# Routing table of a two-layer mixture of experts: one-hot products in exact bfloat16 parts

### Which function is being tuned?

```python
def _attn_ref(q, k, v, a_re, a_im):          # B, H, S, D = 4, 8, 768, 48: a scan over S with a complex decay
    ...

def _moe2_ref(x, modality_id, w_gate, modality_bias, w1, w2):   # N, D, E, F = 3072, 384, 8, 1024
    logits = x @ w_gate + modality_bias[modality_id]
    e_idx = np.argmax(logits, axis=1)
    probs = ...                               # softmax over the experts
    gate_w = probs[np.arange(N), e_idx]
    for e in range(E):
        mask = e_idx == e
        h = np.maximum(x[mask] @ w1[e], 0.0)
        out[mask] = gate_w[mask, None] * (h @ w2[e])

def reference(**kwargs):
    x = _attn_ref(...)                        # reshaped to [3072, 384]
    x = _moe_ref(x, ...)                      # as _moe2_ref, with no modality and no bias
    return _moe2_ref(x, ...)
```

### What was edited?

The token's code (modality times 4096 plus token) is split into a high part (by 256, plus a mark of 64 that tells a used cell) and a low part, and the gate into three parts of which each is exact in bfloat16. `slot_hot` becomes the one-hot times these five parts, in bfloat16, made by one VectorE product; the plain copy is dropped from the matmul, whose output has 160 columns in place of 96. `row_hot` becomes bfloat16 too. `lists` puts the parts together again. The codes are split once a layer, and VectorE's hooks are spread over three slots (values and one-hots at slot 3, order at slot 4 in the second turns; gates at 23, one-hots at 24, order at 25 in the second layer's first).

```diff
@@ -745,6 +745,9 @@
                     if m == counted_in:
                         route.gates(dve, 1, 0, route.spans[0])
                         route.spread(dve, 1, True, 0, *spare)
+                        make_code()
+                        route.codes_split(dve)
+                        route.values(dve, 1)
                     if m == N - 1:
                         route.lists(dve, 1, table, 0, cells, ready)
                         route.order(dve, table, 0)
@@ -758,7 +761,6 @@
                         route.prepare(dve, nc.vector)
                         route.choose(dve, 0, route.spans[0], None, False)
                     if m == N - 2:
-                        make_code()
                         route.hots(dve, 1)
                 copy_x(N - 1, 1)
 
...
@@ -939,13 +941,17 @@
 
     BIG = 4096.0
     CHUNK = 8
+    NS = 32
+    PARTS = 5
+    LOW = 256
+    MARK = 64
 
...
@@ -964,8 +970,14 @@
-        self.row_hots, self.slot_hots = hot_tiles
-        self.sums = t_.sb("sums", [P, 2, 3 * NS])
+        self.row_hots, self.slot_hots, self.slot_ones = hot_tiles
+        self.sums = t_.sb("sums", [P, 2, PARTS * NS])
...
@@ -1029,7 +1041,7 @@
         cols = self.spans[turn - 1]
         hots_before = len(self.chunks(self.spans[0])) if turn > 1 else 0
         row_hot, slot_hot = self.row_hots[turn - 1], self.slot_hots[turn - 1]
-        pe.wait_ge(self.scaled, 2 * turn)
+        pe.wait_ge(self.scaled, turn)
         for n in range(cols):
             if n % self.CHUNK == 0:
                 pe.wait_ge(self.hot, hots_before + n // self.CHUNK + 1)
@@ -1139,22 +1151,45 @@
                                                ALU.arith_shift_right))
         self.then(dve, nc.vector.tensor_copy(self.part[:, :, 0:T], self.part_i[:, :, 0:T]))
 
+    def codes_split(self, dve):
+
+        nc = self.nc
+        high, low = self.value[:, :, 0], self.value[:, :, 1]
+        self.then(dve, nc.vector.tensor_copy(self.token_i[:], self.token[:]))
+        nc.vector.tensor_scalar(self.split_i[:, 0], self.token_i[:], self.LOW.bit_length() - 1, None,
+                                ALU.arith_shift_right)
+        self.then(dve, nc.vector.tensor_scalar(self.split_i[:, 1], self.token_i[:], self.LOW - 1, None,
+                                               ALU.bitwise_and))
+        nc.vector.tensor_copy(low, self.split_i[:, 1])
+        self.then(dve, nc.vector.tensor_copy(high, self.split_i[:, 0]))
+        self.then(dve, nc.vector.tensor_scalar(high, high, float(self.MARK), None, ALU.add))
+
+    def values(self, dve, turn):
+
+        nc, cols = self.nc, self.spans[turn - 1]
+        value = [self.value[:, 0:cols, i] for i in range(self.PARTS)]
+        gate, short, left = self.gate[:, 0:cols], self.short[:, 0:cols], self.left[:, 0:cols]
+        self.then(dve, nc.vector.tensor_copy(short, gate))
+        self.then(dve, nc.vector.tensor_copy(value[2], short))
+        self.then(dve, nc.vector.tensor_tensor(left, gate, value[2], ALU.subtract))
+        self.then(dve, nc.vector.tensor_copy(short, left))
+        self.then(dve, nc.vector.tensor_copy(value[3], short))
+        self.then(dve, nc.vector.tensor_tensor(value[4], left, value[3], ALU.subtract))
+
     def hots(self, dve, turn):
 
-        nc, NS, cols = self.nc, self.NS, self.spans[turn - 1]
-        row_hot, slot_hot = self.row_hots[turn - 1], self.slot_hots[turn - 1]
+        nc, NS, cols, PARTS = self.nc, self.NS, self.spans[turn - 1], self.PARTS
+        row_hot, slot_hot, slot_one = (hot[turn - 1] for hot in (self.row_hots, self.slot_hots, self.slot_ones))
         if turn > 1:
             dve.wait_ge(self.tabled, turn - 1)
-        nc.vector.tensor_tensor(slot_hot[:, 0:cols, 0],
+        nc.vector.tensor_tensor(slot_one[:, 0:cols],
                                 self.const["row"][:, 0:NS].unsqueeze(1).to_broadcast([P, cols, NS]),
                                 self.part[:, 1, 0:cols].unsqueeze(2).to_broadcast([P, cols, NS]), ALU.is_equal)\
             .then_inc(self.slotted, 1)
         dve.wait_ge(self.slotted, turn)
-        nc.vector.tensor_tensor(slot_hot[:, 0:cols, 2], slot_hot[:, 0:cols, 0],
-                                self.gate[:, 0:cols].unsqueeze(2).to_broadcast([P, cols, NS]), ALU.mult)\
-            .then_inc(self.scaled, 1)
-        nc.vector.tensor_tensor(slot_hot[:, 0:cols, 1], slot_hot[:, 0:cols, 0],
-                                self.token[:, 0:cols].unsqueeze(2).to_broadcast([P, cols, NS]), ALU.mult)\
+        nc.vector.tensor_tensor(slot_hot[:, 0:cols],
+                                slot_one[:, 0:cols].unsqueeze(2).to_broadcast([P, cols, PARTS, NS]),
+                                self.value[:, 0:cols].unsqueeze(3).to_broadcast([P, cols, PARTS, NS]), ALU.mult)\
             .then_inc(self.scaled, 1)
         for a in self.chunks(cols):
             b = min(a + self.CHUNK, cols)
@@ -1241,12 +1276,16 @@
             self.then(dve, nc.vector.tensor_copy(sums, cells))
         else:
             self.then(dve, nc.vector.tensor_tensor(sums, self.sums[:, 0], cells, ALU.add))
-        self.then(dve, nc.vector.tensor_copy(self.code_i[:], sums[:, NS:NS + NSLOT]))
+        high, low, *gates = (sums[:, i * NS:i * NS + NSLOT] for i in range(self.PARTS))
+        nc.vector.tensor_tensor(table["gate"][:], gates[0], gates[1], ALU.add)
+        self.then(dve, nc.vector.scalar_tensor_tensor(out=self.code[:], in0=high, scalar=float(self.LOW), in1=low,
+                                                      op0=ALU.mult, op1=ALU.add))
+        nc.vector.tensor_tensor(table["gate"][:], table["gate"][:], gates[2], ALU.add)
+        self.then(dve, nc.vector.tensor_copy(self.code_i[:], self.code[:]))
+        nc.vector.tensor_scalar(table["void"][:], self.code[:], float(self.LOW * self.MARK), self.BIG,
+                                ALU.is_lt, ALU.mult)
         self.then(dve, nc.vector.tensor_scalar(table["of"][:], self.code_i[:], int(self.BIG) - 1, None,
                                                ALU.bitwise_and))
-        self.then(dve, nc.vector.tensor_copy(table["gate"][:], sums[:, 2 * NS:2 * NS + NSLOT]))
-        self.then(dve, nc.vector.tensor_scalar(table["void"][:], sums[:, 0:NSLOT], -self.BIG, self.BIG,
-                                               ALU.mult, ALU.add))
         self.then(dve, nc.vector.tensor_tensor(table["to"][:], table["void"][:], table["of"][:], ALU.add))
         nc.vector.tensor_scalar(table["modality"][:], self.code_i[:], int(self.BIG).bit_length() - 1, None,
                                 ALU.arith_shift_right).then_inc(ready, 1)
...
@@ -1329,13 +1368,16 @@
         ps_x = [t_.ps(f"ps_x{j}") for j in range(2)]
         ps_h = [t_.ps(f"ps_h{b}") for b in range(NB)]
         ps_y = [t_.ps(f"ps_y{j}") for j in range(2)]
-        row_hot = t_.sb("row_hot", [P, NSLOT, P])
-        slot_hot = t_.sb("slot_hot", [P, NSLOT, 3, 32])
+        row_hot = t_.sb("row_hot", [P, NSLOT, P], BF16)
+        slot_hot = t_.sb("slot_hot", [P, NSLOT, Route.PARTS, Route.NS], BF16)
+        slot_one = t_.sb("slot_one", [P, NSLOT, Route.NS])
...
@@ -1556,7 +1598,7 @@
                 def hook(L, n):
                     if (L, n) == (0, 1):
                         first.exponent(act, 2, first.spans[0], first.T)
-                    if (L, n) == (0, 24):
+                    if (L, n) == (0, 23):
                         route.exponent(act, 1, 0, EARLY)
                     if (L, n) == (1, 1):
                         route.exponent(act, 2, EARLY, NSLOT)
@@ -1635,7 +1679,10 @@
                     if (L, n) == (0, 2):
                         first.gates(dve, 2, first.spans[0], first.T)
                         first.spread(dve, 2, False, 1, within(first.T), over_all(first.T))
+                    if (L, n) == (0, 3):
+                        first.values(dve, 2)
                         first.hots(dve, 2)
+                    if (L, n) == (0, 4):
                         first.order(dve, tables[0][1], 1)
                     if (L, n) == (0, 5):
                         first.lists(dve, 2, tables[0][1], 1, cells, ready[0])
@@ -1643,13 +1690,17 @@
                         nc.vector.tensor_copy(token[:], tables[0][1]["of"][:]).then_inc(bias_made, 1)
                         added[0] += 1
                         dve.wait_ge(bias_made, added[0])
+                        route.codes_split(dve)
                     if (L, n) == (0, EARLY):
                         dve.wait_ge(logit_made, EARLY + 2)
                         route.choose(dve, 0, EARLY, tables[0][1]["void"], False)
-                    if (L, n) == (0, 24):
+                    if (L, n) == (0, 23):
                         route.gates(dve, 1, 0, EARLY)
                         route.spread(dve, 1, True, 0, within(EARLY), over_all(EARLY))
+                    if (L, n) == (0, 24):
+                        route.values(dve, 1)
                         route.hots(dve, 1)
+                    if (L, n) == (0, 25):
                         route.order(dve, tables[1][0], 0)
```

(40 more changed lines are left out.)

### Where does the old version spend its time?

One profiled execution on the slowest core, in us unless ns is written; L12 is line 12 of the kernel. 1 busy time (PEld: TensorE's weight loads), 2 busy tenths in 40 slices (PEclk: granted clock), 3 DMA queues, 4 the chain that ended last, 5 costly groups with the idle time before them and its releaser, 6 DMA issues.

```text
span 954.1 us, 17463 instructions
## 1 busy us (share of the span) xinstructions
PE 865.5 (91%) x6130; PEld 716.6 (75%) x6131; DVE 450.7 (47%) x1137; ACT 295.5 (31%) x472; POOL 299.4 (31%) x333
## 2 busy tenths in 40 slices
PE   0468999989898799999999999997999999999995
PEld 0348788878698777877788777886878877788773
DVE  7678596876667368533344434864271000000000
ACT  6956776968342111111111111111110111111110
POOL 6573737455300221322223222142212222222221
PEclk9879999999799899999999999998999999999998
DMA  9243636635469344575455555445001140004320
GB/s 286 45 116 84 159 92 151 152 81 125 108 131 319 117 167 151 183 266 189 177 175 195 196 196 190 150 167 185 32 12 48 40 174 34 33 33 173 113 91 22
DMA packets 134731, 127.73 MB, mean 134 GB/s; under 512 B 95180, under 2 KB 119796, under 8 KB 134512
## 3 DMA queue, kind: packets, MB, share of 16 engines
q1 hardware_dynamic: 119840, 94.41, 31.9%
q0 software_dynamic: 7232, 21.05, 6.4%
q10 hardware_dynamic: 7568, 11.04, 4.3%
HBM read 107.59 MB, written 20.05 MB: 134 GB/s over the span
## 4 chain that ended last, share of the span: by engine, by line
PE 62%; DMA 2%; issue 1%; POOL 0%; SPq 0%; DVE 0%; POOLq 0%; ACTq 0%
PE e_ps_h L1702 30%; PE e_ps_y L1711 28%; DMA all_ring<-in_moe_w_dram 2%; PE e_ps_x L1690 2%; PE e_ps_t L1036 2%; POOL out_dram L1493 0%; SPq L1274 0%; DVE e_y L1581 0%; PE e_ps_r L1025 0%; PE e_ps_r L1024 0%; POOLq L1397 0%; SPq L1433 0%; POOLq L1491 0%; ACTq L1522 0%
## 5 line engine op out<-in xcount | busy, mean ns | idle before, releaser
L1702 PE MATMUL e_ps_h<-e_x_t,all_ring 128*128 128x128 f32 x2592 | 302.6, 277 | 2.4 <-DMA all_ring<-in_moe_w_dram 1.4
L1702 PEld LDWEIGHTS e_ps_h<-e_x_t,all_ring 128*128 128x128 f32 x2592 | 297.6, 194 | 3.7 <-issue 3.7
L1711 PE MATMUL e_ps_y<-all_ring,e_h 128*128 128x384 f32 x864 | 287.6, 486 | 0.0
L1711 PEld LDWEIGHTS e_ps_y<-all_ring,e_h 128*128 128x128 f32 x864 | 160.2, 190 | 100.0
L1539 ACT ACTIVATE e_h<-e_ps_h 128x512 f32<-128x512 f32 x108 | 64.5, 597 | 239.9 <-PE e_ps_h L1702 239.9
L1528 ACT COPY e_x_t<-e_ps_x 128x384 f32<-128x384 f32 x56 | 26.8, 478 | 287.0 <-PE e_ps_x L1690 287.0
L1587 DVE SCALAR_TENSOR_TENSOR e_terms<-e_y,e_wg 128x384 f32<-128x384 f32 x232 | 113.5, 554 | 1.3
L1493 POOL DMA_INDIRECT x_dram<-e_y,e_to x29 | 33.9, 1170 | 215.3 <-DVE e_y L1581 215.3
L1581 DVE TENSOR_SCALAR e_y<-e_ps_y,all_t1b_gate 128x384 f32<-128x384 f32 x17 | 10.5, 617 | 174.0 <-PE e_ps_y L1711 174.0
L1493 POOL DMA_INDIRECT out_dram<-e_y,e_to x25 | 25.5, 1019 | 193.6 <-DVE e_y L1581 191.9
L1581 DVE TENSOR_SCALAR e_y<-e_ps_y,all_t0b_gate 128x384 f32<-128x384 f32 x21 | 13.0, 617 | 111.2 <-PE e_ps_y L1711 109.0
(11 more groups left out here) (325 smaller groups left out, 1073.6 us busy)
## 6 DMA issues: line engine op xcount, KB each, us to landing
all_ring<-in_moe_w_dram SPq DMA_DIRECT2D x38, 1536.0 KB, 9.0
all_ring<-in_moe_w_dram ACTq DMA_DIRECT2D x4, 1536.0 KB, 11.3
all_ring<-in_a_re_dram SPq DMA_DIRECT2D x12, 384.0 KB, 3.7
all_ring<-in_a_im_dram SPq DMA_DIRECT2D x12, 384.0 KB, 4.4
all_ring<-in_q_dram SPq DMA_DIRECT2D x12, 384.0 KB, 4.8
all_ring<-in_k_dram SPq DMA_DIRECT2D x12, 384.0 KB, 5.0
at_vb<-in_v_dram SPq DMA_DIRECT2D x24, 192.0 KB, 4.1
at_vs<-in_v_dram SPq DMA_DIRECT2D x48, 96.0 KB, 3.3
```

Of the source, the lines that this page charges most:

```text
L1702: last = nc.tensor.matmul(ps_h[f // FB][:, f % FB * P:(f % FB + 1) * P], w1_sb[:, b, c, f * P:(f + 1) * P], x_t[:, j % 2, c], start=(c == ...
L1711: last = nc.tensor.matmul(ps_y[j % 2][:, 0:DO], h[:, f], w2_sb[:, b, f], start=(f == 0), stop=(f == FC - 1))
```

### How fast was the old version?

| what | value |
|---|---|
| median of 3 runs | 954.48 us |
| the profiled execution, and its span | 955.81 us, 954.1 us |
| TensorE busy, share of the span | 865.5 us, 91% |
| VectorE busy | 450.7 us, 47% |
| fills on the chain that ended last | line 1036, 2% |
| TensorE's wait for weights at line 1702 | 1.4 us in 2 waits, the longest 0.9 us |
| VectorE, one product for `slot_hot` of 24 columns (768 elements) | 0.96 us |
| VectorE, `row_hot` of 8 columns (1024 elements) | 1218 ns |

### Did it help?

Change in run time: -0.55%.

The changed kernel takes 948.29 us, the median of 9 runs, against 954.09 us before: a ratio of 0.9945, 95% interval 0.9918 to 0.9971. It is faster, by 5 to 6 us. 943.5 us had been forecast, with a range of 939 to 949.5: the median lies inside the range, but the gain is about half of the 11 us expected. All times here are of fast executions: one of the kernel before, measured beside the shifted kernels, took 1316.82 us at a granted clock of 0.66 and is left out.

What follows compares the result with a forecast made beforehand. The prediction took TensorE to bound the kernel behind the attention stage, fills included. 954.5 us less 11.9 us for the expert-stage fills plus 1 us lost in attention gave 943.5 us, 8 times in 10 between 939 and 949.5.

Steps and rivals of the forecast that it cites:

- what the fills cost and what they would cost: Expert stages: three float32 fills take 17.1 us of the chain for 77 column products; in bfloat16 5.2 us.
- 0.42 ns a column for a bfloat16 product: Expert-stage fills: pace per column and pass, from 384-column products; with half of 0.11 us for the load, 0.067 us a product.
- VectorE's additional work in the expert stages: Slots 3 and 4: five-part product about 4.3 us instead of 1.9, six 0.2 us operations; ends near 377 us, off the path.
- the sum: Whole kernel: 954.5 us less 11.9 us from the expert-stage fills, plus 1 us lost in attention, giving 943.5 us.
- the waits for weights: TensorE's waits, at most 0.9 us, hang on transfers issued as a slot ends, so they move along.
- the forecast's term for the attention stage: Attention stage: fill shrinks from 3.7 to about 1.1 us, masks start some 2.8 us later; taken as cancelling, 1 us lost.

### Why the prediction missed half of the gain

**Right: what the fills cost and what they would cost.** The forecast said that the chain behind the attention stage runs from product to product and that 17.1 us of float32 fills become 5.2 us in bfloat16. They became 5.3 us. With the new fills done three times over the kernel took 956.83 us against 946.54 us, 10.3 us more for 10.7 us of TensorE time, so this time counts in full. One number in it was right by luck: the forecast took 0.42 ns a column for a bfloat16 product from 16 records of 384 columns in 5.16 us, by calling each of them two passes, while it had counted each record of the fill as one. A record there takes 0.84 ns a column, and no row before the run showed that a bfloat16 one takes half of that; measured it is 0.069 us for 160 columns, 0.43 ns.

**Right: VectorE's additional work in the expert stages costs nothing.** The product of all parts took 4.16 us (4.3 forecast), and VectorE's last one-hot matrix, done near 378.7 us, lies ahead of the fill at 384.3 us. No profile shows TensorE waiting for VectorE behind the attention stage.

**Wrong, and the main cause of the missing half: the sum had no term for what the change does to the rest of TensorE's program.** It took the removed durations off the chain, let the waits for weights "move along" unchanged, and left the place of the code out. But the change also takes instructions out. A float32 column is four instructions (two weight loads, two products), a bfloat16 one is two: the profile counts 154 loads and 154 products for the 77 columns before, 77 and 77 after. Ahead of the second layer stand 62 columns, so its code begins 124 instructions earlier.

TensorE's program comes to it over DMA while it runs. The page of either kernel has a queue of its own for that, with 61 packets of 16 KB (queue: packets, MB, share of 16 engines):

```profile
q8 instruction: 61, 1.00, 0.4%
```

In the two kernels with the longest TensorE programs (fills three times, and before moved by 132) there are 62. At the first slot of the second layer one of these packets comes late. In all eight profiles it starts 3.1 to 3.5 us behind the slot's first transpose, and TensorE goes on 1.2 to 1.7 us after it has landed, 5.4 to 6.1 us behind that transpose. In the changed kernel's first profile the packet lands at 665.1 us and TensorE goes on at 666.8. What differs is how much work stands ahead of the point at which TensorE needs the block. Before, it was 13 w1 products, which ran meanwhile (3.12 us) and left a pause of 0.4 us. In the changed kernel the point lies ahead of all of them: TensorE stands idle for 4.4 us. The 48 products themselves take 7.14 us, no longer than the 13 and 35 before (3.12 + 4.07 = 7.19 us); in the changed kernel's second profile they take 7.72.

Two runs move the code and change nothing else. With 124 idle instructions at the start of the program, which put the code back to where it was, the changed kernel has 13 products, 0.34 us of pause and 35 products, and took 943.24 us, a ratio of 0.9886 to before (0.9843 to 0.9928) in place of 0.9945 (0.9918 to 0.9971). With 132 at the start of the unchanged kernel, which moves its code to where the changed one has it but for a whole block (124 + 132 = 256), the gap of 4.1 us appears, and that kernel took 959.34 us, a ratio of 1.006 (1.0036 to 1.0084). So the place of the code is worth some 5 us, as much as the gain that was missed; for the changed kernel the two intervals overlap slightly, and the profiles show it more clearly than the times. That 943.24 us is nearly the time forecast for the change is partly luck, as the forecast's term for the attention stage was too small as well.

What each profile shows at the two spots (first the slot at the layer boundary from end to end, us; then the wait for weights at the slot near 421 us):

| kernel | fills | TensorE idle ahead of the w1 products | boundary slot | wait for weights |
|---|---|---|---|---|
| before, two profiles | float32 | 0.4, 0.4 | 19.5, 19.4 | 0.5, 0.4 |
| before, with VectorE's additional work in attention | float32 | 0.4 | 19.2 | 0.5 |
| changed, two profiles | bfloat16 | 4.4, 4.3 | 22.7, 23.2 | 1.9, 1.9 |
| changed, fills three times | bfloat16 | 4.3 | 22.8 | 0.3 |
| changed, program moved by 124 | bfloat16 | 0.4 | 19.2 | 0.4 |
| before, program moved by 132 | float32 | 4.1 | 23.1 | 1.8 |

The Trainium skill, page "Runtime: NRT & Kernel Launch", section "Instruction fetch mechanics", says that an engine streams its program in blocks of 256 instructions over a DMA queue of its own, that it fetches ahead only in sequence, and that a taken branch into a block not yet there has to wait for it. The runs agree: the packets are of 16 KB, and a shift by 124 in one kernel and by the complement to 256, 132, in the other turn the two into each other's picture. The count agrees as well. In the kernel before, the pause falls 26 instructions (13 products) behind the start of the products. One block earlier and with the code moved by 124, that point lies 106 instructions ahead of the products (26 - 256 + 124 = -106), between them and the slot's transposes, which begin 152 instructions ahead of them in the built program, with a branch between. The kernel with the fills three times over has its code 60 instructions behind that of the kernel before, so the point lies 34 ahead of the products, and its gap stands there too. By the same section of the Trainium skill the crossing of a block is otherwise mostly hidden; at this slot, behind a branch, the traces show 0.1 to 4.4 us that are not.

The gap falls beside a transfer of 3 MB of weights at some 400 GB/s, but nothing shows that this transfer is its cause. Where two such packets follow each other fastest, they start 3.1 to 3.5 us apart beside this transfer, and 3.1 to 3.4 us apart near the end of the kernel, where next to nothing else is moved.

**Also missed in that step: the wait for weights.** The forecast took these waits (at most 0.9 us) as unchanged. The one near 421 us grew by 1.4 us. It comes and goes with the place of the code, as the table shows. The transfer itself takes longer on the chain then, 12.3 to 12.4 us in place of 10.9 to 11.1. In each of the three profiles with the long transfer a 16 KB packet of TensorE's program starts while it is under way, 5.0 to 7.1 us behind its start; in none of the five others does one. No run isolates this, so why the transfer takes longer stays open.

**Right in kind, too small in size: the attention stage.** The forecast had the shorter fill and the later masks cancel, with 1 us lost. VectorE's masks do come late: TensorE waits between 1.4 and 3.8 us for them in the four profiles of kernels with the bfloat16 tables. From the start of the last state products to the first TensorE record of the experts (a transpose) these took 24.6, 22.7, 23.7 and 24.7 us, the three with the float32 tables and no additional VectorE work 23.1, 21.7 and 21.7 us: a mean of 23.9 against 22.2, 1.7 us lost, with ranges that overlap. The fill itself took 1.3 to 2.3 us, not the 1.1 us forecast, and 3.7 us before. With VectorE's additional work there and the old fill kept, the stretch took 4.7 us more than in a profile of the kernel before, and the kernel 958.35 us against 952.71 and 955.07 us in two measurements of the kernel before: with the new, shorter fill 3 us of these 4.7 do not arise.

The sum with the measured terms: 11.8 us won in the fills, less 0.35 us for a short pause and slower products behind the second fill (0.11 us, and 5.60 us in place of 5.36); 3.5 us given back at the layer boundary, 1.4 us at the wait for weights, 1.7 us in the attention stage. That leaves 4.9 us, against a measured 5.8 us (954.09 to 948.29), whose interval reaches from 2.8 to 7.8 us.

### What carries over to other kernels?

A change that adds or removes instructions of an engine moves all the code behind them, and where a block of the program comes late, as behind a branch, the place at which it begins decides how much work can run meanwhile. So ahead of a verdict on a change of half a per cent, look at the gaps marked "issue" at branches and loop ends, in two profiles of each kernel. If one has appeared, move the program with idle instructions at a spot where the engine waits anyway: here it didn't delay the changed kernel's first product, and it tells the effect of the change from that of its place; it may be worth as much as the change (5 us of 954 here). And a delay of an engine that isn't the bottleneck can cost more than its own length when the bottleneck engine waits for it once and then runs its next products slower.

### What did the runs show of the hardware?

- TensorE's place in its own program is worth 5 us in 950: with nothing changed but 132 semaphore increments ahead of the first product, the kernel before went from 954.04 to 959.34 us, of which its profile shows 3.6 us at the layer boundary and 1.3 us at one wait for weights.
- TensorE's program comes over DMA in packets of 16 KB, and its arrival can stop the engine: at the first slot of the second layer the packet starts 3.1 to 3.5 us behind the slot's first transpose and TensorE goes on 1.2 to 1.7 us after it landed, in eight profiles, beside 400 GB/s of weights. The fastest succession of two packets is 3.1 us, there and where next to nothing else is moved.
- Behind an idle stretch TensorE runs slower for a while. Behind the 4.6 us wait at the layer boundary 13 products took 3.12 us in the kernel before, 0.24 us each at a granted clock of 0.50, and the 35 behind the pause 0.116 us each at 1.00: the two levels, 1.2 and 2.4 GHz. Behind the 3.00 us wait for the masks, 16 score products took 3.01 us in place of 1.97 us, at a granted clock of 0.65. But not every wait does so: behind 1.9 us of waiting for weights 48 products took 7.25 us in one profile of the changed kernel and 5.62 us in the other.
- In the records a bfloat16 product of 160 columns with its weight load takes 0.069 us on the chain, a float32 one of 96 columns 0.111 us for each of its two passes: the product with more columns is the faster one by more than three to one.
- One and the same kernel spreads over 12 us from run to run (947 to 959 us before), twice the effect of this change: a single profile of each kernel would have put 3 us of one execution's late weights down to the change.
